# Transposes and V products issued in turn in four of the six tiles of an attention head

**Profiler page.** The page is one execution under the profiler, slowest core; times in us unless marked ns, Lnnn a source line. Parts: engine busy times, 40 slices in busy tenths (PEclk is TensorE's granted clock), DMA queues, the critical chain, the costliest instruction groups (busy, mean ns, idle before and its releaser), DMA issues.

```text
span 760.7 us, 11592 instructions
## 1 busy us (share of the span) xinstructions
PE 748.3 (98%) x3784; PEld 643.4 (85%) x3784; DVE 671.3 (88%) x755; ACT 586.0 (77%) x1067; POOL 607.7 (80%) x512
## 2 busy tenths in 40 slices
PE   7999999999999999999999999999999999999998
PEld 4899999999998788888888888888788888888886
DVE  6889899888996999998987889989999899859984
ACT  6889998989995677676655767789878887768874
POOL 5778898898835999889876799979987787748874
PEclk9999999999999999999999999999999999999999
DMA  6646665754710233000000012211200100010001
GB/s 180 167 103 177 164 143 141 191 153 113 166 35 1 56 109 86 28 1 1 0 1 1 0 56 74 71 50 56 79 6 1 56 0 1 1 56 2 1 0 56
DMA packets 35243, 49.11 MB, mean 65 GB/s; under 512 B 3720, under 2 KB 20360, under 8 KB 35184
## 3 DMA queue, kind: packets, MB, share of 16 engines
q1 hardware_dynamic: 35184, 48.38, 23.7%
HBM read 26.42 MB, written 3.15 MB: 39 GB/s over the span
## 4 chain that ended last, share of the span: by engine, by line
PE 61%; POOL 4%; DVE 2%; issue 1%; ACT 1%; POOLq 0%
PE bank L628 10%; PE bank L630 10%; PE bank L629 10%; PE bank L655 6%; PE bank L657 5%; PE bank L656 5%; PE bank L665 5%; PE bank L664 5%; PE bank L663 5%; DVE bank L1025 1%; POOL g_lo L1188 1%; POOL t_e L1180 1%; POOL t_g L1171 1%; POOL t_u L1166 0%; POOL w_b L1206 0%
## 5 line engine op out<-in xcount | busy, mean ns | idle before, releaser
L1188 POOL TENSOR_TENSOR g_lo<-t_g,g_hi 128x512 fp32r<-128x512 f32 x96 | 125.1, 1304 | 62.5 <-ACT g_hi L827 62.5
L1014 DVE RECIPROCAL bank<-t_d 128x512 f32<-128x512 f32 x48 | 160.9, 3352 | 12.9 <-ACT t_d L801 12.7
L1025 DVE RECIPROCAL bank<-t_e 128x512 f32<-128x512 f32 x48 | 160.8, 3351 | 1.5 <-POOL t_e L1180 1.5
L911 DVE TENSOR_SCALAR_CACHE_REDUCE prob<-ps_s 128x768 f32<-128x768 f32 x96 | 90.9, 949 | 6.6 <-PE ps_s L523 5.3
L628 PE MATMUL bank<-x_hi,w_b 128*128 128x512 f32 x240 | 93.5, 390 | 0.4 <-DVE t_g L1022 0.4
L630 PE MATMUL bank<-x_hi,w_b 128*128 128x512 f32 x240 | 93.4, 389 | 0.0
L629 PE MATMUL bank<-x_lo,w_b 128*128 128x512 f32 x240 | 93.4, 389 | 0.0
L695 ACT ACTIVATE prob<-prob,nmax 128x768 f32<-128x768 f32 x96 | 89.9, 937 | 2.7 <-DVE prob L911 2.1
L827 ACT ACTIVATE g_hi<-t_g 128x512 fp32r<-128x512 f32 x96 | 60.0, 625 | 27.7 <-DVE t_g L1028 25.8
L801 ACT ACTIVATE t_d<-t_u,cst 128x512 f32<-128x512 f32 x48 | 34.8, 725 | 60.4 <-POOL t_u L1166 38.9
L1166 POOL TENSOR_TENSOR t_u<-t_u,t_e 128x512 f32<-128x512 f32 x48 | 63.1, 1314 | 15.7 <-ACT t_u L788 14.9
(11 more groups left out here) (145 smaller groups left out, 2157.9 us busy)
## 6 DMA issues: line engine op xcount, KB each, us to landing
w_raw<-moe_w_in_dram SPq DMA_DIRECT2D x32, 256.0 KB, 2.7
w_raw<-moe_w_out_dram SPq DMA_DIRECT2D x32, 256.0 KB, 2.7
q_raw<-q_dram SPq DMA_DIRECT2D x8, 384.0 KB, 4.6
k_raw<-k_dram SPq DMA_DIRECT2D x8, 384.0 KB, 4.6
v_raw<-v_dram SPq DMA_DIRECT2D x8, 384.0 KB, 4.7
out_dram<-w_raw SPq DMA_DIRECT2D x12, 256.0 KB, 2.1
qb<-q_hi SPq DMA_DIRECT2D x15, 192.0 KB
qa<-q_hi SPq DMA_DIRECT2D x15, 192.0 KB
```

The source lines that it names most:

```text
L911: nc.vector.tensor_scalar(prob[:, t % 3, :].rearrange("p (o k) -> p o k", o=2), ps_s[:, t % 2, :, 0:HALF], MASKED, FAR, ALU.min, ALU.min, ...
L1014: nc.vector.reciprocal(inverse[:, :], t_d[:]).then_inc(rc_ok, 1)
L1025: nc.vector.reciprocal(inverse[:, :], t_e[:, j, :]).then_inc(rc_ok, 1)
L1188: tt(g_lo[:, f % 4, :], t_g[:, f % 2, :], g_hi[:, f % 4, :].bitcast(F32), ALU.subtract).then_inc(gl_ok, 1)
```

**Old kernel.**

| what | value |
|---|---|
| time, median of 3 (lowest to highest) | 762.12 us (762.04 to 763.19) |
| the profiled execution's own time | 762.45 us |
| its span | 760.7 us |
| PE busy, weight load busy | 748.3 us, 643.4 us |
| DVE, ACT, POOL busy | 671.3, 586.0, 607.7 us |
| transposes of the probabilities into ps_t (L534) | 393 records, mean 274 ns |
| granted clock of TensorE, every slice | 9 tenths or more |

**Task.**

```python
mask = q_bucket[:, :, :, None] == k_bucket[:, :, None, :]
scores = scale * np.matmul(q, k.transpose(0, 1, 3, 2))
scores = np.where(mask, scores, -1000000000.0)
scores = scores - np.max(scores, axis=-1, keepdims=True)
attn = np.exp(scores)
attn = attn / (np.sum(attn, axis=-1, keepdims=True) + 1e-09)
return np.matmul(attn, v).astype(np.float32)
```

**Change tried.** In tiles 1, 2, 4 and 5 of a head, where the six transposes and a part of four V products are issued one behind the other, one new function issues them in turn: transpose, V product, four times over, then the last two transposes. The semaphore for a bank of transposes (t_ok) is still raised by the third and sixth transpose. The wait for pt_lo now stands ahead of the first product that reads it. Tiles 0 and 3, and the first tiles of the first head, are as before. Nothing else is changed, and the same instructions run.

```diff
+            def transpose_and_v(i, s, t, h, c, part):
+
+                n = (2 * i + s) * QT + t
+                pe.wait_ge(ex_ok, n + 1)
+                for kt in range(QT):
+                    o, use = kt // OT, tile_use(i, s, t, kt // OT)
+                    if kt % OT == 0:
+                        bank_read(use)
+                    z = tr(turn[bank_of[use]][:, kt % OT * P:(kt % OT + 1) * P], prob[:, t % 3, kt * P:(kt + 1) * P], ident)
+                    if kt % OT == OT - 1:
+                        z.then_inc(t_ok, 1)
+                    j = 4 * part + kt
+                    if part == 1 and kt == 2:
+                        pe.wait_ge(ptl_ok, lows(h, OT * (c + 1)))
+                        if c == AWAY // OT:
+                            pe.wait_ge(away_ok, h + 1)
+                    if kt < 4:
+                        x = mm(ps_o[:, 0:HALF], va[:, h % 2, j % QT, :],
+                               (pt_hi, pt_lo)[j // QT][:, c, j % QT, :, :].rearrange("p t q -> p (t q)"),
+                               start=False, stop=j == 2 * QT - 1)
+                    if part == 2 and kt == 3:
+                        x.then_inc(pv_ok, 1)
+
...
             def head(i, s):
                 for t in range(QT):
-                    transpose_probs(i, s, t)
                     if t < OT and not first(i, s):
                         part = *before(i, s), 1, t
                     else:
                         part = (i, s, 0, t - OT) if t >= OT else None
                     if part and t in (1, 2, 4, 5):
-                        probs_v(*part)
+                        transpose_and_v(i, s, t, 2 * part[0] + part[1], *part[2:])
+                    else:
+                        transpose_probs(i, s, t)
                     ahead(scores, i, s, t + 3)
                     if part and t in (0, 3):
                         probs_v(*part)
```

**After the run.** The kernel now needs 0.6% more time.

The changed kernel took 767.46 us (median; 767.09 to 767.71), the kernel before 762.65 us beside it: a ratio of 1.006, with a 95% interval of 1.0048 to 1.0073. It is 4.8 us slower.

The account below looks back on a forecast made before the run. TensorE bounds attention; alternation changes its pace by nothing, and new waits of 0.05 to 0.1 us at some 30 places add 1.5 to 3 us. Forecast 763.8 us, 8 times in 10 between 758.5 and 769 us.

Parts of the forecast that it names:

- TensorE sets the end, and only its pace or its waits count: In attention TensorE, busy 170.92 of 172 us, is the bound; only its own pace or its waiting moves the end.
- The alternation gives TensorE nothing: In alternated tiles, a transpose and V product cost 0.11 + 0.18 us in either order, so TensorE gains nothing.
- The strongest rival: V product loads hide behind half a transpose: 0.03 us saved at 248 pairs, 7 us, 755 us; faster by over 0.2%: 0.20.
- The results come 0.35 and 0.7 us later: In alternated tiles, the third transpose comes 0.35 us later, behind two V products, the sixth 0.7 us later, behind four.
- The step that failed: Plain tile behind an alternated one: bank wanted 1.70 us after filling, pt_lo needs 1.64; 0.05 to 0.1 us at some 30 places.
- The mechanism that the prediction named: A plain tile behind an alternated one wants its bank 1.70 us after filling, not 2.05, leaving almost no slack.

**Why the prediction was right in direction and range, and too low.**

The main cause of the loss: alternation lets the banks of transposes fill later, ScalarE and VectorE hand this on through closed-up queues, and TensorE waits for its bank at the first transpose of tile 1 behind each pair of heads. From tile 0's first transpose to tile 1's, seven such places went from 2.51 to 2.98 us, 3.3 us of a span that grew by 5.1 us. Filling the banks of one tile late without alternating anything made the same waits (0.31 to 0.33 us each) and a kernel slower by a ratio of 1.0036; alternating in the second head of each pair alone gave a ratio of 1.0055, where the whole change gave 1.006.

- **TensorE sets the end, and only its pace or its waits count: right.** Every part of the loss that could be placed is a delay of its starts; the same instructions ran on all engines.
- **The alternation gives TensorE nothing: right, and it costs a little.** A transpose and a V product in turn cost 0.287 us (0.027 + 0.260, medians of the starts), against 0.109 + 0.174 = 0.283 us in runs of their own. Over 248 pairs that is an estimated loss of 1.0 us, a term that the prediction put at nothing; tiles 4 and 5, where nothing waits, took 0.02 to 0.03 us longer each. It reads as a load that does not fit behind a short transpose, a reading that no run tested: the product is recorded 0.03 us behind it but lets the next one start only 0.26 us on, 0.09 us more than a product behind a product. The Trainium skill, in "TensorE: Matmul & The Clock Gate", section "LDWEIGHTS (loading the stationary operand)", gives P / 1.2 ns for P columns, which for 128 is 107 ns; the 0.11 us between the loads of the first two score products in the kernel before (200.62 and 200.73) agrees.
- **The strongest rival, 755 us by hiding a product's load behind half a transpose: refuted** by the same pair of starts; no run that alternated was faster. It could have been settled before: in the kernel before, the first V product behind a run of transposes starts 0.028 us behind the last one and lets the next start 0.257 us later, so nothing was hidden there either.
- **The results come 0.35 and 0.7 us later: right for the transposes, and too coarse for what follows.** The third transpose of a tile starts 0.36 us later. pt_lo, which is what frees a bank, was ready 0.5 us later for a first bank (tile 4 of a second head: 2.48 us into the tile and not 1.96) and also 0.5 us later for a second (2.94 and not 2.43). With that tile put back to plain it was just as late, 2.48 and 2.94 us: the lateness came down ScalarE's queue from the tiles ahead, and the prediction counted each tile's own alone.
- **The step that failed: where the slack is least, and so how much a wait costs.** The prediction took one distance, from a bank's filling in an alternated tile to its reuse in the plain tile right behind it, found it barely enough, and charged 0.05 to 0.1 us at some 30 places, 1.5 to 3 us. In the changed kernel these places do not wait: not the plain tile 3 behind tile 2 (in the second heads tile 2 takes 2.10 us and not 2.07, tile 3 2.19 and not 2.23), nor the plain tile 0 behind tile 5; in all 26 such plain tiles from the third head to the last but one the sixth transpose starts 0.54 to 0.56 us behind the first, as before (0.54 to 0.55). Instead 0.47 us is lost at each of seven places, two tiles further on, where the tile that fills the bank is itself plain. The start of a pair has an extra use of the three banks, so tile 1 takes the bank of tile 0, and the profile before already had no slack there: the first pt_lo of tile 0 ended at 208.63 and the first transpose of tile 1 stood at 208.78, when TensorE's own work ahead of it would have let it start at 208.61. That the forecast 1.5 to 3 us lies near the 3.3 us found is luck: few places at a high price in place of many at a low one.
- **Lateness was taken for something that plain tiles take back.** With tile 5 of the second heads put back to plain the kernel still took 767.18 us, and with tiles 4 and 5 put back 766.58 us: three plain tiles recovered little of the lateness of tiles 1 and 2 (tile 0 of the next pair still took 2.78 us; 2.98 with the whole change, 2.51 before). The mechanism that the prediction named does exist, but it shows where a plain tile was put behind an alternated one: tile 5 then took 2.21 us and not 2.05, and in a kernel alternated in the first heads only, tile 1 of the second heads took 2.59 us and not 2.33.
- **What stays open.** About 0.7 us of the longer span stands ahead of the third head, where the runs differ among each other by as much. The last head adds 0.8 us, of which a wait for pt_lo longer by 0.34 us (0.63 and not 0.29) is seen and the rest not assigned. In the profiled run of the changed kernel the granted clock was 0.63 on average from 12 to 16 us, part of it at the lower level of 1.2 GHz (TensorE had been busy for 2.66 of the 4 us before; in the kernel before the change it was busy for 2.10 there, and its clock stayed at 1.00); an execution whose clock was 1.0 throughout took 767.31 us, so the loss is not due to this. A kernel that alternates and still fills its banks on time was not tried.

**What to carry to other kernels.**

Reordering the busiest engine's instructions without changing their sum still changes when its results leave, and the engines that free its buffers may have no gap in which to catch up. Before spreading producers out, follow the buffer with the least slack, through the queues of all engines that must touch it, to the next reuse and past it, above all at the boundaries where an extra use shortens the rotation; a wait there comes round every time, and here the tiles behind gave back a quarter to a third of it at most (0.7 of 2.7 us with one tile alternated, 1.3 of 4.1 us with one tile late). To hide a load behind other work, check both directions: in an alternation the long neighbour's load also stands behind the short one, and the trace before, wherever the two already meet, has the price of that.

**What the runs showed of the hardware that was not expected.**

- A matmul's record can begin well before its weights are in: behind a transpose the V product's record starts 0.03 us on, at 205.95 in the changed kernel, while its weight load is recorded from 205.92 to 206.11. It is 0.42 us long, in the kernel before too (0.42 behind a transpose, 0.34 behind another product). Only the sum of both steps of a pair tells its cost.
- The idle column is short of what a wait costs. Seven waits shown as 0.32 us lengthened their tile by 0.47 us, and the stall inside the six transposes at 141.41 (1.06 us and not 0.82) has no wait among TensorE's matmuls at all; only the row of the weight load shows it, as 0.26 us. The recorded length of a transpose, 0.27 us, covers the gap to the next start, which is 0.11 us when nothing waits.
